# Moving the choice of batch 0 and of the first expert to GpSimd, the slot table to step 13, and the low parts of w1 to VectorE

## What was changed

- The choice of batch 0 (which expert each row takes) leaves VectorE but for its two reductions; GpSimd does the elementwise steps. The choice of the first expert likewise: VectorE makes the key and its maximum, GpSimd the rest, after its work on the value sums of the last pair.
- The table of slots of batch 0 and its reading go from the end of step 12 to step 13, in another bank. The last spread of the value means on GpSimd goes behind the gathers.
- All four low parts of w1 of the first expert are made on VectorE: one in step 15, three after it. GpSimd makes none. ScalarE makes the high parts one step later.
- The logits of batch 1 and its queue use another bank.
- In the first two groups of the first product, the products with the low part of w1 come last (hi x hi and hi x lo first). The gate table comes after group 6 instead of 5.

```diff
@@ -234,7 +234,7 @@
             x_ps = [ps(f"x_ps{i}", [P, 512]) for i in range(CJ)]
             h_ps = [ps(f"h_ps{i}", [P, 512]) for i in range(2)]
             y_ps = [ps(f"y_ps{i}", [P, 512]) for i in range(3)]
-            early_ps = [h_ps[1], y_ps[0], y_ps[1]]
+            early_ps = [h_ps[1], x_ps[2], y_ps[0]]
 
 
             q_loaded = [sem(f"q_loaded{i}") for i in range(2)]
@@ -275,8 +275,13 @@
             warmed = sem("warmed")
             lg_done = sem("lg_done")
             early_lg_copied = sem("early_lg_copied")
-            counts_copied = sem("counts_copied")
+            key_ready = sem("key_ready")
             chain = sem("chain")
+            early_chain = sem("early_chain")
+            early_top_ready = sem("early_top_ready")
+            early_tie_ready = sem("early_tie_ready")
+            early_first_ready = sem("early_first_ready")
+            served_ready = sem("served_ready")
             below_ready = sem("below_ready")
             expo_done = sem("expo_done")
             chosen_ready = sem("chosen_ready")
@@ -591,19 +596,71 @@
                     pool.tensor_tensor(token_payload[:, batch_tiles(b)], payload(b, slice(0, 2)), one_hot(b, 2), ALU.mult
                                        ).then_inc(token_payload_ready, 1)
 
-                for p in range(1, PAIRS):
-                    if p + 1 < PAIRS:
-                        edges(p + 1)
-                    else:
-                        pool.wait_ge(route_set, 2 + ROUTE_CONSTS)
-                        pool.wait_ge(row_part_set, 1)
-                        token_payloads(0)
+                links_done = [0]
+
+                def link(instruction, count=1):
+
+                    links_done[0] += count
+                    instruction.then_inc(early_chain, 1)
+                    pool.wait_ge(early_chain, links_done[0])
+
+                def tie_early():
+
+                    mine = batch_tiles(0)
+                    mx = top_logit[:, mine].unsqueeze(2).to_broadcast([P, TB, E])
+                    pool.wait_ge(early_lg_copied, 1)
+                    pool.wait_ge(early_top_ready, 1)
+                    pool.tensor_tensor(below[:, mine], early_lg[:], mx, ALU.subtract).then_inc(below_ready, 1)
+                    pool.wait_ge(below_ready, 1)
+                    link(pool.tensor_scalar(tie[:, mine], below[:, mine], 0.0, None, ALU.is_equal))
+                    pool.tensor_tensor(tie[:, mine], tie[:, mine], order[:].unsqueeze(1).to_broadcast([P, TB, E]),
+                                       ALU.mult).then_inc(early_tie_ready, 1)
+
+                def choose_early():
+                    mine = batch_tiles(0)
+                    pool.wait_ge(early_tie_ready, 1)
+                    pool.wait_ge(early_first_ready, 1)
+                    link(pool.tensor_tensor(tie[:, mine], tie[:, mine],
+                                            first[:, mine].unsqueeze(2).to_broadcast([P, TB, E]), ALU.subtract))
+                    pool.tensor_scalar(chosen[:, mine], tie[:, mine], 0.0, None, ALU.is_equal).then_inc(chosen_ready, 1)
+
+                def choose_first():
+
+                    pool.wait_ge(key_ready, 2)
+                    link(pool.tensor_scalar(mark[:], key[:], top_key[0:1, 0:1], None, ALU.is_equal))
+                    link(pool.tensor_tensor(place[:], mark[:], order[0:1, :], ALU.mult))
+                    half = E // 2
+                    while half:
+                        link(pool.tensor_tensor(place[:, 0:half], place[:, 0:half], place[:, half:2 * half], ALU.add))
+                        half //= 2
+                    pool.tensor_scalar(first_expert[:], place[:, 0:1], -1.0, float(E), ALU.mult, ALU.add
+                                       ).then_inc(first_ready, 1)
+
+                def count_served():
+
+                    link(pool.tensor_tensor(early_counts[:], key[:], order[0:1, :], ALU.subtract))
+                    link(pool.tensor_scalar(early_counts[:], early_counts[:], 1.0 / (2 * E), float(CAP),
+                                            ALU.mult, ALU.min))
+                    pool.tensor_tensor(served[:], early_counts[:], mark[:], ALU.mult).then_inc(served_ready, 1)
+
+                for p in range(1, PAIRS - 2):
+                    edges(p + 1)
                     spread_vsum(p)
-                    if p + 1 < PAIRS:
-                        summaries(p + 1)
-                        fold_values(p + 1)
+                    summaries(p + 1)
+                    fold_values(p + 1)
                     if p == 3:
                         pool.memset(xg[:], 0.0).then_inc(xg_cleared, 1)
+
+                pool.wait_ge(route_set, 2 + ROUTE_CONSTS)
+                pool.wait_ge(row_part_set, 1)
+                tie_early()
+                edges(PAIRS - 1)
+                choose_early()
+                token_payloads(0)
+                spread_vsum(PAIRS - 2)
+                summaries(PAIRS - 1)
+                fold_values(PAIRS - 1)
+                choose_first()
 
 
                 pool.wait_ge(xg_cleared, 1)
@@ -612,11 +669,9 @@
                 first_served = first_of(pool)
                 pool.wait_ge(early_slots_ready, 1)
                 gather(pool, 0, early_token, first_served, TB * P)
-
-                for c in range(DC // 2, DC):
-                    pool.wait_ge(w1_hi_done, c + 1)
-                    pool.tensor_tensor(w1_lo[:, c, :], w1_raw[:, c, :], w1_hi[:, c, :].bitcast(F32), ALU.subtract
-                                       ).then_inc(w1_split, 1)
+                spread_vsum(PAIRS - 1)
+
+                count_served()
                 token_payloads(1)
 
                 def gate_payloads():
@@ -774,10 +829,10 @@
                     pair, half = divmod(G, 2)
                     if G >= 2:
                         copy_x(G - 2)
-                    if half == 1 and pair + 2 < PAIRS:
+                    if half == 1 and pair + 1 < PAIRS:
                         copy_vsum(pair + 1)
-                    if G == 12:
-                        copy_vsum(PAIRS - 1)
+                    if G == LAST:
+                        split_w1(0, False, range(DC // 2, DC))
                     if G == 10:
                         copy_lg(0)
                     if G + 1 < STEPS:
@@ -791,14 +846,12 @@
                         copy_q(pair + 2, 1)
                     if G == 11:
                         exps_of_logits(0)
-                    if G == 13:
+                    if G == 14:
                         split_w1(0, False, range(0, DC // 2))
-                    if G == 14:
-                        split_w1(0, False, range(DC // 2, DC))
 
                 split_x(0, early_ps)
+                copy_lg(1)
                 copy_x(LAST - 1)
-                copy_lg(1)
                 act.wait_ge(x_turned, LAST + 1)
                 act.activation(x_t[1][:, DC - 1, UNIT_T:UNIT_T + P], out_ps[:, 0:P], ACT.Copy).then_inc(x_copied, 1)
                 exps_of_logits(1)
@@ -935,20 +988,6 @@
 
                 def queue_in(bank):
                     return bank[:, 0:(TB + 1) * E].rearrange("p (n e) -> p n e", e=E)
-
-                def choose_first():
-
-                    dve.wait_ge(counts_copied, 1)
-                    link(dve.scalar_tensor_tensor(out=key[:], in0=early_counts[:], scalar=float(2 * E), in1=order[0:1, :],
-                                                  op0=ALU.mult, op1=ALU.add))
-                    link(dve.tensor_reduce(top_key[:], key[:], AX.X, ALU.max))
-                    link(dve.tensor_scalar(mark[:], key[:], top_key[0:1, 0:1], None, ALU.is_equal))
-                    dve.scalar_tensor_tensor(out=served[:], in0=early_counts[:], scalar=float(CAP), in1=mark[:],
-                                             op0=ALU.min, op1=ALU.mult).then_inc(chain, 1)
-                    link(dve.tensor_tensor(place[:], mark[:], order[0:1, :], ALU.mult), 2)
-                    link(dve.tensor_reduce(count_f[:], place[:], AX.X, ALU.max))
-                    dve.tensor_scalar(first_expert[:], count_f[:], -1.0, float(E), ALU.mult, ALU.add
-                                      ).then_inc(first_ready, 1)
 
                 def slots_of(bank, tokens, ready):
                     table = bank[:, 0:CJ * E * 2].rearrange("p (j e c) -> p j e c", j=CJ, e=E)
@@ -1010,11 +1049,19 @@
                     if G + 1 < STEPS:
                         row_max(G + 1, 0)
                         row_max(G + 1, 1)
+                    if G == 13:
+                        dve.wait_ge(early_table_done, 1)
+                        slots_of(out_ps, early_token, early_slots_ready)
                     copy_probs(G, 0)
                     copy_probs(G, 1)
+                    if G == LAST:
+                        split_w1(0, [0])
                     if G == 10:
                         dve.wait_ge(lg_done, 1)
                         dve.tensor_copy(early_lg[:], lg_of(turn_ps[1])).then_inc(early_lg_copied, 1)
+                        dve.wait_ge(early_lg_copied, 1)
```

(131 more changed lines are left out.)

## The program it belongs to

```python
# attention, per head
k_sum = k.reshape(B, H, nb, 32, D).max(axis=3)
v_sum = v.reshape(B, H, nb, 32, D).mean(axis=3)
scores_l = where(|i - j| < 16, scale * q @ k.T, -1e9)
scores_s = scale * q @ k_sum.T + log(32)
a = softmax([scores_l, scores_s]);  x = a @ [v, v_sum]     # 2 batches x 8 heads x 768 x 64
# mixture of experts on the 1536 rows of x (512 wide), 8 experts, top 1
logits = x @ w_gate
expert_idx = argmax(logits, axis=1)
gate_w = softmax(logits)[expert_idx]
# the first 384 rows of each expert, in order, are kept; the others give 0
h = relu(x_of_expert @ w1[e])          # 512 -> 1024
y = h @ w2[e]                          # 1024 -> 512
out[i] = gate_w[i] * y[expert_idx[i], pos[i]]
```

## The kernel as it stood

| what | value |
|---|---|
| median of 3 runs | 219.8 us |
| profiled execution: its own time / its span | 219.96 us / 218.2 us |
| TensorE busy | 188.9 us (87%) |
| VectorE busy / ScalarE busy / GpSimd busy | 121.8 us (56%) / 104.8 us (48%) / 81.8 us (37%) |
| chain of waits, by engine | PE 65%, DVE 11%, DMA 8%, issue 5%, POOL 4% |
| stretch 66 to 98 us (steps 11 to 15): PE busy, granted clock | 24.03 us of 32.00, 0.84 |
| stretch 98 to 127.6 us (first product, routing of batch 1): PE busy, granted clock | 25.36 us of 29.60, 1.00 |
| stretch 127.6 to 172 us: PE busy, granted clock | 44.40 us of 44.40, 1.00 |
| GpSimd, low parts of two chunks of w1 | 91.01 to 96.66 us |
| GpSimd, the three gathers of the first expert | 82.37 to 86.22 us |
| GpSimd, last spread of the value means (L538) | 77.08 to 78.53 us |

### Profiler output for the unedited kernel

How to read it: one execution, slowest core, us unless ns; L and a number is a source line. 1 busy time by engine, 2 the same in 40 slices (tenths; PEclk the granted TensorE clock), 3 DMA queues, 4 the chain that set the end, 5 groups by cost and what they waited for, 6 DMA issues and landing times.

```text
span 218.2 us, 5003 instructions
## 1 busy us (share of the span) xinstructions
PE 188.9 (87%) x1784; PEld 161.4 (74%) x1784; DVE 121.8 (56%) x265; ACT 104.8 (48%) x238; POOL 81.8 (37%) x151
## 2 busy tenths in 40 slices
PE   0597999999998589759997689999999999999970
PEld 0476778688776477558986678899998889998850
DVE  3537989888868986866864565015578004560000
ACT  2357779779863737804333373134386115441110
POOL 7348863767553535370046001116200117300112
PEclk9999999999999967969999999999999999999996
DMA  5799999999799469807999932925640112400111
GB/s 144 194 205 233 219 130 257 205 177 261 181 199 317 105 220 321 284 14 244 373 414 410 369 107 63 321 101 188 197 158 34 48 48 68 124 0 3 48 48 48
DMA packets 35061, 38.62 MB, mean 177 GB/s; under 512 B 20128, under 2 KB 23712, under 8 KB 35040
## 3 DMA queue, kind: packets, MB, share of 16 engines
q1 hardware_dynamic: 33152, 32.44, 53.5%
q0 software_dynamic: 1680, 5.51, 7.4%
q10 hardware_dynamic: 208, 0.39, 0.6%
HBM read 29.68 MB, written 8.65 MB: 176 GB/s over the span
## 4 chain that ended last, share of the span: by engine, by line
PE 65%; DVE 11%; DMA 8%; issue 5%; POOL 4%; SPq 3%; ACT 2%; POOLq 1%; DVEq 0%
PE y_ps L1378 23%; PE h_ps L1360 17%; PE out_ps L1167 6%; DMA qn<-in_q 4%; PE score_ps L1137 3%; PE prob_ps L1151 3%; DMA vn<-in_v 3%; PE score_ps L1126 2%; PE turn_ps L1107 2%; DVE w_lo L971 2%; PE turn_ps L1174 2%; DVE nmax L874 1%; DVE prob_t L882 1%; PE x_ps L1239 1%; DMA out<-y,scatter_idx 1%
## 5 line engine op out<-in xcount | busy, mean ns | idle before, releaser
L990 DVE SCALAR_TENSOR_TENSOR h_lo<-h_ps,h_hi 128x384 fp32r<-128x384 f32 x24 | 13.3, 553 | 40.9 <-ACT h_hi L809 40.9
L657 POOL DMA_INDIRECT out<-y,scatter_idx x9 | 9.0, 1002 | 65.8 <-ACT y L818 61.0
L1360 PE MATMUL h_ps<-x_hi,w_hi 128*128 128x384 f32 x96 | 31.6, 339 | 0.4 <-DVE h_lo L990 0.4
L1360 PE MATMUL h_ps<-x_hi,w_lo 128*128 128x384 f32 x96 | 31.2, 335 | 0.0
L1360 PE MATMUL h_ps<-x_lo,w_hi 128*128 128x384 f32 x96 | 31.2, 335 | 0.0
L1378 PE MATMUL y_ps<-w_hi,h_hi 128*128 128x512 f32 x72 | 28.2, 392 | 0.0
L1378 PE MATMUL y_ps<-w_hi,h_lo 128*128 128x512 f32 x72 | 28.1, 390 | 0.0
L1378 PE MATMUL y_ps<-w_lo,h_hi 128*128 128x512 f32 x72 | 28.1, 390 | 0.0
L720 ACT ACTIVATE prob<-score_ps,nmax 128x118 f32<-128x118 f32 x96 | 25.4, 361 | 5.1 <-DVE nmax L874 5.0
L809 ACT ACTIVATE h_hi<-h_ps 128x384 fp32r<-128x384 f32 x24 | 11.8, 492 | 31.0 <-PE h_ps L1360 31.0
L818 ACT ACTIVATE y<-y_ps,gate_now 128x512 f32<-128x512 f32 x9 | 6.2, 690 | 35.5 <-PE y_ps L1378 35.5
(11 more groups left out here) (191 smaller groups left out, 349.4 us busy)
## 6 DMA issues: line engine op xcount, KB each, us to landing
w_raw<-in_moe_w SPq DMA_DIRECT2D x24, 512.0 KB, 5.9
qn<-in_q SPq DMA_DIRECT2D x8, 384.0 KB, 5.8
vn<-in_v SPq DMA_DIRECT2D x8, 384.0 KB, 5.7
out<-zeros SPq DMA_DIRECT2D x1, 3072.0 KB, 15.7
vwin<-in_v SPq DMA_DIRECT2D x16, 176.0 KB
kn<-in_k SPq DMA_DIRECT2D x7, 384.0 KB, 4.2
x_rows<-x_tok SPq DMA_DIRECT2D x1, 1536.0 KB, 7.9
vwin<-in_v SPq DMA_DIRECT2D x16, 82.5 KB
```

The lines of the kernel that those rows point to most:

```text
L657: pool.indirect_dma_start(out=out[:], out_offset=bass.IndirectOffsetOnAxis(ap=scatter_idx[:, j:j + 1], axis=0), in_=y[j][:], in_offset=Non ...
L990: dve.scalar_tensor_tensor(out=h_lo[:, g, :], in0=h_ps[g % 2][:, 0:CAP], scalar=0.0, in1=h_hi[:, g, :].bitcast(F32), op0=ALU.max, op1=ALU. ...
L1360: last = pe.matmul(h_ps[g % 2][:, 0:CAP], a[:, c, g * P:(g + 1) * P], b[:, c, :], start=at == 0, stop=at == DC * 3 - 1)
```

## Expected

VectorE was taken to bound steps 10 to 15, with TensorE busy throughout from 127.6 us. About 7.5 us won, less 0.7 and 1.5 us, plus 0.7 us for the gate table, gave 6 us: 213.8 us, range 210.5 to 218.

## Timing with the edit

Run time went down by 3.0%.

The changed kernel takes 212.95 us (median of 10 runs, 210.66 to 215.01); before it was 219.57 us (10 runs). The ratio is 0.970, 95% interval 0.9645 to 0.9755: 6.6 us less. Its profiled execution took 212.91 us with a span of 211.2 us.

A forecast was written before the change was run, and what follows sets the result against it.

The forecast's parts named there:

- The choices: Steps 10 and 11: moving most of each choice from VectorE to GpSimd takes about 1.8 us off each step.
- The clock: Step 15: products run slowly after TensorE's idle time; a faster clock there perhaps wins 0.4 us more.
- The low parts of w1: Low part behind the probabilities' copy wins 3.2 us in step 15, leaving VectorE wins 0.4 in step 13; 1.5 lost after.
- The last spread: Step 14: GpSimd's last spread of the value means, now behind the gathers, may hold the step by 0.7 us.
- The gate table: First product of the first expert: the later table loses its 1.40 us wait, of which 0.7 us counted as gain.
- The rival: GpSimd limits steps 12 to 14, delaying w1 and last spread 4 us; low parts cost 4 us behind: 220 us.

## Afterwards

### Why the time was as forecast, and its terms were not

The forecast was 213.8 us, faster by 6 us; measured were 212.95 us and 6.6 us. The sum came out, but by luck in its parts, through misses that cancelled: too little for the gate table and nothing for a faster clock in step 13, against too much for the low parts of w1 and too little for GpSimd's hold on step 14.

The main cause of the gain is that TensorE waits less in two places, and it needs both. One is the gate table of the first expert, now after group 6 of the first product: with it alone put back after group 5 the changed kernel took 216.76 us, ratio 0.988 to the kernel before, so 4.0 of the 6.6 us hang on that line (by an estimate give or take 2 us). The other is VectorE in steps 10 and 11, freed from the two choices: with these alone put back the kernel took 215.02 us, 2.5 us more (give or take 1.8 us). A kernel with these two parts and nothing else was not run.

- **The choices, forecast at 1.8 us each.** Right in mechanism and about right in size. By the traces the normalization of step 11 came 2.14 us earlier relative to that of step 10, and the maxima behind it 2.0 us more. Part of what left VectorE was itself a collision: of the 2.24 us of the choice in step 10, 1.26 us were one operation beside a copy of GpSimd (68.95 to 70.41 us), the same operation as took 0.21 us in the routing of batch 1. GpSimd named the first expert at 77.93 us against 76.57 us before, later and not at the same time, but the loads of w1 were not missed in the changed kernel: ScalarE's high parts began there as soon as its exponentials were done.
- **What they gave back, not forecast.** The comparisons of step 12 took 3.26 us, not 1.48, since GpSimd's folding of the values now ran beside them (73.33 to 76.20 us). Step 12 was therefore only 0.23 us shorter than before. One comparison of the six took 1.42 us, beside a GpSimd instruction of 1.27 us, the shortest 0.31 us. With the choices back on VectorE the two no longer met and the comparisons took 1.46 us. The Trainium skill ("SBUF — State Buffer", section "SBUF: two separate sides") says that VectorE and GpSimd share a pair of ports under "an exclusive lock, not a bandwidth split": of a GpSimd instruction and a VectorE instruction that needs the pair, the one that starts first has it for the whole instruction. The trace agrees in size; that these comparisons need the pair no run shows otherwise than by their times.
- **The clock, forecast at 0.4 us and only in step 15.** Its larger part was in step 13. Before, TensorE had waited 1.95 us and 0.56 us for VectorE around the two choices and 1.51 us for GpSimd's folding, and from 78 to 85 us its granted clock was 0.54; the scores there took 1.46 us. In the changed kernel it was 1.00 from 75 to 81 us, and they took 0.84 us. Step 13 came 2.3 us earlier relative to step 12. Against that the changed kernel lost the clock after its wait in step 14: 0.62 from 86 to 90 us. The two levels are 2.4 GHz and 1.2 GHz, and both falls stand behind idle time of TensorE. Where the clock falls differs between executions of the same code: in the kernel with only the gate table put back, the same code up to there, it was 0.76 from 78 to 85 us and 1.00 from 86 to 90 us, and the first product began at 93.90 us instead of 95.74. So of the 2.3 us in step 13 some may be chance. The Trainium skill ("TensorE: Matmul & The Clock Gate", section "What's actually happening") says that the throttled state is the default and activity releases it. The falls seen here agree with that, though not every idle time brought one.
- **The low parts of w1, forecast at 3.2 us in step 15 and 0.4 us in step 13, less 1.5 us behind: 2 us net.** This step failed. The low part ahead of the copy did cost TensorE 1.65 us when it was put back, and took 3.01 us instead of 1.22. But with one low part ahead of that copy, one behind step 15 and two on GpSimd again the kernel took 213.03 us, 0.4 us more than changed (give or take 1.8 us), and 0.71 us more by the trace at the second expert's rows. The traces show two reasons. In step 15 the gain was smaller than forecast: TensorE took 5.68 us from its product with the values in step 14 to that in step 15 before, 4.53 us in the changed kernel, whose clock had fallen behind the wait for GpSimd, and 6.13 us with the low parts back; where the clock stayed at 1.00 (86 to 90 us), in the kernel with only the gate table put back, it took 2.97 us. Behind step 15 the two further low parts on VectorE stand between the routing steps of batch 1, and cost about 1 us of the 1.8 us by which the lead shrank there, from 6.29 to 4.53 us. The forecast took a wait ended by VectorE (2.62 us) for a gain in full. The 0.4 us of step 13 were tested by no run.
- **The last spread, forecast at 0.7 us.** TensorE waited 3.15 us for it, and step 14 gave 1.88 us of the lead back. Yet with the spread ahead of the gathers the kernel took 212.72 us against 212.95, by the ratios 0.2 us more, which is no difference: TensorE then waited 1.61 us for the gathered rows. A visible wait of 3.15 us was worth nothing that the times can show, since another stood behind it.
- **The gate table, forecast at 0.7 us.** The step that was mis-sized most. Moved alone in the kernel before it brought 1.4 us by the ratio (0.2 to 2.5) and 2.5 us by the trace; in the changed kernel its undoing costs 4.0 us. The forecast saw only the wait of 1.40 us for GpSimd's payloads. It did not see the chain that begins with the end of group 6 and ends with the slots' gates, 4.5 us, under which the table now hides (idle time 1.14 us, not 2.46). The traces split the worth, counted from the writing of the table of all slots (`slot_token`) to the turning of the second expert's rows. With the gate table after group 6 this takes 15.03 us in the changed kernel and 15.05 us in the kernel before with that one line changed. With it after group 5 it takes 17.56 us in the kernel before, 18.42 us in the kernel with choices, low parts and gate table put back, and 19.64 us with the gate table alone put back. In the last two GpSimd's payloads come later, and TensorE waits 2.27 and 2.26 us for them instead of 1.40, though in all three it arrives about 8.4 us after that table: GpSimd's first gather takes 1.8 us there instead of 1.1 and one of its casts, beside a subtraction of VectorE, 1.2 us instead of 0.2; the payloads themselves take 0.8 us, not 1.6. The last 1.22 us are the clock, 0.75 in the stretch behind the table; it fell once more behind the turning, which cost another 1.5 us. In the kernel with three parts back it stayed at 1.00 behind waits of the same length. So the clock's share of the 4.0 us belongs to that execution; how often it falls there is not shown.
- **The rival, 220 us with GpSimd as the limit of steps 12 to 14.** GpSimd did become the limit of step 14, for 3.15 us. It did not decide the time.

With the choices, the low parts and the gate table put back together, the kernel was no faster than before the change (220.32 us, ratio 1.014, interval 0.9995 to 1.0286). So the rest of the change won nothing in sum; neither the order of the first product's groups, nor the slot table or the last sum of values in step 13, was run by itself.

### What to carry to other kernels

When an engine is relieved, follow its lead to the next thing that another engine must deliver (here GpSimd's last spread, for which TensorE then waited 3.15 us): unless that comes earlier too, the lead turns into waiting, and on TensorE the waiting can cost the clock as well (0.62 from 86 to 90 us). Whether it does can differ between executions of the same code, so one trace does not price it. Independent work that must be done anyway belongs into a gap between a result and the long chain that others make of it, not ahead of it. The length of a wait is not what its removal brings: here 3.15 us in the trace were worth nothing measurable (0.2 us), 1.65 us little more (0.4 us, also within the noise), and 1.40 us of waiting with the chain behind it 1.4 us alone and 4.0 us in the changed kernel.

### What the runs showed of the hardware

A GpSimd chain is disturbed as easily as VectorE: GpSimd's small cast of 128x12 took 0.22 to 0.24 us alone and 1.15 us while VectorE subtracted a 128x1024 chunk (1.22 us) beside it, in the run with the gate table after group 5. In the kernel before, two of GpSimd's subtractions of a chunk took 5.65 us, and VectorE's beside them 3.18 us instead of 1.2 us. Moving work from VectorE to GpSimd therefore pays in full only where the two do not meet: GpSimd's later work can come to run beside VectorE's, as its folding did beside the comparisons (3.26 us instead of 1.48).

TensorE's clock is not decided by the length of one wait. Behind waits of 2.26 and 2.46 us it fell to 0.75 and 0.57 in one kernel; behind waits of 2.27 and 2.46 us at the same two places it stayed at 1.00 in another.
